# Startup of a fused attention and feed-forward kernel: loads of the first pair, order at the first tile's border

### Which function is being tuned?

```python
q_d = q.reshape(B, H, Sd, factor, D).mean(axis=3)      # k_d and v_d likewise, factor = 4
out_d = sm_attn(q_d, k_d, v_d)
out_up = np.repeat(out_d, factor, axis=2)
mask = np.abs(pos[:, None] - pos[None, :]) < factor
scores = scale * np.matmul(q, k.transpose(0, 1, 3, 2))
scores = np.where(mask, scores, -1000000000.0)
...
out_local = np.matmul(attn, v)
return (out_up + out_local).astype(np.float32)
...
h = x @ w_in                                            # layer 1
g = h * (1.0 / (1.0 + np.exp(-h)))
x = g @ w_out
h = x @ w_in                                            # layer 2
r = np.maximum(h, 0.0)
g = s * (r * r) + b
out = g @ w_out
```

### What was edited?

There are four parts. (1) The two loads of q rows of the first pair are issued by ScalarE instead of SyncE, which then issues only the pair's third load, k. (2) Unit 0's mask matmul and local scores wait for the loads, the cleared q tile and the cleared maxima; only its pooled score matmul waits for the pooled sums. The first `keep_warm` has 14 matmuls instead of 20, and VectorE's wait for the constants follows the first sums. (3) VectorE's edge mask (`set_edges`) is made in the middle of tile 0 instead of ahead of the first sums. (4) At the border, TensorE takes the transposes of unit 8 and the scores of unit 9 ahead of tile 0's first matmul instead of inside it, attends unit 8 at the 24th step of the tile's first slot instead of the 39th, and the transposes of unit 8 wait for one x sum fewer; VectorE normalises unit 8 ahead of splitting unit 7's x into its low part.

```diff
--- before.py
+++ after.py
@@ -87,14 +87,14 @@
-TRANS_AT, SCORES_AT, ATTEND_AT, LAST_ATTEND_AT = 9, 15, 38, 34
+TRANS_AT, SCORES_AT, ATTEND_AT, LAST_ATTEND_AT, FIRST_ATTEND_AT = 9, 15, 38, 34, 23
 PASSES = [(0, 0), (0, 1), (1, 0)]
-WARM_START, WARM_COPIES, WARM_FIRST_SOFTMAX, WARM_SOFTMAX = 20, 3, 16, 3
+WARM_START, WARM_COPIES, WARM_FIRST_SOFTMAX, WARM_SOFTMAX = 14, 3, 16, 3
 SUMS_ORDER = [("v", 0), ("qk", 1), ("v", 1), ("fill", 0), ("qk", 2), ("fill", 1), ("v", 2), ("fill", 2), ("qk", 3),
@@ -287,6 +287,7 @@
         x_high = sem("x_high")
         zeroed = sem("zeroed")
         scales_set = sem("scales_set")
+        maxima_cleared = sem("maxima_cleared")
         wst_in = [sem(f"stage_in_loaded_{i}") for i in range(WSLOTS)]
         wst_out = [sem(f"stage_out_loaded_{i}") for i in range(WSLOTS)]
@@ -388,7 +389,7 @@
                     if not (isinstance(half, int) and n < 4):
                         sp.wait_ge(scored, n - 2)
-                    for r in range(2):
+                    for r in range(2 if n else 0):
                         sp.dma_start(qk_f[r * D:(r + 1) * D, buf, r * HALF:(r + 1) * HALF],
                                      qk[batch, par, u + r, :, 0:HALF]).then_inc(qk_loaded[buf], 16)
                     sp.dma_start(qk_f[:, buf, 2 * HALF:], qk[batch, par, u:u + 2, :, HALF:].rearrange(
@@ -577,8 +578,13 @@
                     n, half, par, batch, u = w
                     buf, m = slots(n, half, u)
                     own = u % 2
+                    if k == (0 if n else SCORES - 1):
+                        pe.wait_ge(qkd_summed, m + 1)
                     if k == 0:
-                        pe.wait_ge(qkd_summed, m + 1)
+                        if n == 0:
+                            pe.wait_ge(q_cleared, 2)
+                            pe.wait_ge(qk_loaded[0], 48)
+                            pe.wait_ge(maxima_cleared, 2)
                         if not masked_by_pe(n):
                             pe.wait_ge(probs_ready, n)
                         elif n >= 2:
@@ -607,7 +613,7 @@
                             pe.wait_ge(x_summed, n)
                     elif k == 0:
                         pe.wait_ge(probs_ready, n + 1)
-                        if not startup(n):
+                        if n > H:
                             pe.wait_ge(x_summed, n)
                         elif n >= 2:
                             pe.wait_ge(x_summed, n - 1)
@@ -672,11 +678,11 @@
                 def small(h, u, k):
-                    if k == TRANS_AT:
+                    if k == TRANS_AT and u:
                         trans_unit(unit(h, u))
-                    if k == SCORES_AT:
+                    if k == SCORES_AT and u:
                         score_unit(unit(h, u + 1))
-                    if k == (ATTEND_AT if u < H - 1 else LAST_ATTEND_AT):
+                    if k == (LAST_ATTEND_AT if u == H - 1 else ATTEND_AT if u else FIRST_ATTEND_AT):
                         attend_unit(unit(h, u))
                 def turn(t, g):
@@ -798,6 +804,8 @@
                     attend_unit(unit(first, u))
                     if u < H - 1:
                         keep_warm(WARM_SOFTMAX)
+                trans_unit(unit(first, H))
+                score_unit(unit(first, H + 1))
                 tile1(0, 0, (1, 1, 0), fill=True, rows=False)
                 for t in range(1, N1 - 1):
                     tile1(t, t % 2, prepared(t))
@@ -1067,6 +1075,9 @@
                         if f >= LAG_OUT:
                             fill_out(1, f - LAG_OUT)
+                for r in range(2):
+                    sc.dma_start(qk_f[r * D:(r + 1) * D, 0, r * HALF:(r + 1) * HALF],
+                                 qk[0, 0, r, :, 0:HALF]).then_inc(qk_loaded[0], 16)
                 for u in range(-2, H):
                     first_slot(u)
                 tile0((1, 1, 0))
@@ -1225,13 +1236,10 @@
                     h = (0, 0, 0)
                     if u + 2 <= H:
                         maxima(unit(h, u + 2))
-                    if u < H - 1:
-                        if w := unit(h, u + 1):
-                            normalise(w)
+                    if w := unit(h, u + 1):
+                        normalise(w)
                     if w := unit(h, u):
                         evacuate(w)
-                    if u == H - 1:
-                        normalise(unit(h, H))
                 def first_sums():
@@ -1354,6 +1362,8 @@
                 def tile0(h):
                     for u in range(H):
                         slot(h, u, 0, True)
+                        if u == H // 2:
+                            set_edges()
                     evacuate(unit(h, H - 1))
@@ -1370,16 +1380,15 @@
                 ve.memset(o_down[0:1, 3:4], 0.0).then_inc(masked, H + 1)
                 ve.memset(o_down[0:1, 4:5], 0.0).then_inc(x1_ready, C)
                 for o in works:
-                    ve.memset(o.neg_max, 0.0)
+                    ve.memset(o.neg_max, 0.0).then_inc(maxima_cleared, 1)
                 ve.memset(o_down[0:1, 1:2], 0.0).then_inc(L[0].y_evac, C)
                 ve.memset(o_down[0:1, 2:3], 0.0).then_inc(L[1].y_evac, NJ2)
                 ve.wait_ge(L[0].g_ready, 2)
                 ve.wait_ge(L[1].y_evac, NJ2)
-                ve.wait_ge(consts, 2)
                 ve.wait_ge(scales_set, 1)
                 ve.wait_ge(masked, H + 1)
-                set_edges()
                 first_sums()
+                ve.wait_ge(consts, 2)
                 for u in range(-2, H):
                     first_slot(u)
                 tile0((1, 1, 0))
```

### Where does the old version spend its time?

One profiled execution on the slowest core, in us unless ns is written; L12 is line 12 of the kernel. 1 busy time (PEld: TensorE's weight loads), 2 busy tenths in 40 slices (PEclk: granted clock), 3 DMA queues, 4 the chain that ended last, 5 costly groups with the idle time before them and its releaser, 6 DMA issues.

```text
span 939.3 us, 15644 instructions
## 1 busy us (share of the span) xinstructions
PE 923.6 (98%) x5975; PEld 852.5 (91%) x5975; DVE 438.8 (47%) x909; ACT 372.5 (40%) x999; POOL 459.9 (49%) x444
## 2 busy tenths in 40 slices
PE   8999999799999999999999999999999999999998
PEld 8899999799999999999999988888888888888897
DVE  5577536647556466574655642233224222322232
ACT  5666443434544545435345632232224222322332
POOL 6677557959778688685652222213222222222222
PEclk9999999999999999999999999999999999999999
DMA  6655363343342522522006530011002000100000
GB/s 171 194 149 174 80 152 87 86 113 83 89 109 64 133 69 60 147 62 61 25 22 218 158 104 1 1 54 37 0 1 89 0 0 0 67 0 0 33 13 23
DMA packets 87170, 68.75 MB, mean 73 GB/s; under 512 B 38720, under 2 KB 73024, under 8 KB 87104
## 3 DMA queue, kind: packets, MB, share of 16 engines
q1 hardware_dynamic: 87104, 67.86, 26.6%
HBM read 52.76 MB, written 15.08 MB: 72 GB/s over the span
## 4 chain that ended last, share of the span: by engine, by line
PE 87%; DVE 4%; ACT 3%; POOL 3%; issue 1%; DMA 1%; SPq 0%; ACTq 0%; POOLq 0%; DVEq 0%
PE pH L815 21%; PE pY L830 21%; PE pH L758 17%; PE pY L763 16%; PE pS L593 3%; PE pS L596 1%; PE pO L657 1%; DVE w_in_hl L319 1%; POOL weighted L1521 1%; PE pO L643 1%; PE pO L619 1%; DVE w_out_hl L319 1%; POOL g_hl L319 1%; ACT w_in_hl L854 1%; POOL x_hl L319 1%
## 5 line engine op out<-in xcount | busy, mean ns | idle before, releaser
L319 POOL TENSOR_TENSOR g_hl<-act,g_hl 128x288 fp32r<-128x288 f32 (+2 forms) x208 | 200.5, 964 | 443.7 <-ACT g_hl L854 443.3
L763 PE MATMUL pY<-g_hl,w_out_hl 128*128 128x288 f32 x1536 | 236.9, 298 | 2.5 <-POOL g_hl L319 2.5
L758 PE MATMUL pH<-x_hl,w_in_hl 128*128 128x288 f32 x1518 | 230.4, 299 | 4.4 <-POOL x_hl L319 3.2
L758 PEld LDWEIGHTS pH<-x_hl,w_in_hl 128*128 128x128 f32 x1518 | 210.6, 189 | 5.4 <-issue 4.3
L763 PEld LDWEIGHTS pY<-g_hl,w_out_hl 128*128 128x128 f32 x1536 | 212.0, 188 | 3.4 <-POOL g_hl L319 3.4
L815 PE MATMUL pH<-x_hl,w_in_hl 128*128 128x512 f32 (+1 forms) x960 | 208.4, 368 | 0.0
L830 PE MATMUL pY<-w_out_hl,g_hl 128*128 128x512 f32 x864 | 207.8, 390 | 0.0
L815 PEld LDWEIGHTS pH<-x_hl,w_in_hl 128*128 128x128 f32 x960 | 169.0, 188 | 31.0
L830 PEld LDWEIGHTS pY<-w_out_hl,g_hl 128*128 128x128 f32 x864 | 161.3, 188 | 33.1 <-POOL g_hl L319 0.3
L1408 DVE TENSOR_TENSOR act<-act 128x512 f32<-128x512 f32 (+1 forms) x80 | 55.5, 694 | 270.6 <-ACT act L1091 270.6
L854 ACT ACTIVATE g_hl<-act 128x288 fp32r<-128x288 f32 (+2 forms) x208 | 103.9, 500 | 191.0 <-DVE act L1410 103.8
(11 more groups left out here) (141 smaller groups left out, 759.5 us busy)
## 6 DMA issues: line engine op xcount, KB each, us to landing
qk_f<-qk SPq DMA_DIRECT2D x32, 292.0 KB, 3.3
vd_f<-vp SPq DMA_DIRECT2D x64, 144.0 KB
stage_in<-w_in SPq DMA_DIRECT2D x32, 256.0 KB, 2.9
stage_out<-w_out SPq DMA_DIRECT2D x32, 256.0 KB, 2.9
v_loc<-vp SPq DMA_DIRECT2D x24, 240.0 KB, 5.0
score_bands<-act SPq DMA_DIRECT2D x48, 114.8 KB, 2.4
qk_f<-qk SPq DMA_DIRECT2D x64, 72.0 KB, 2.7
x_scratch<-y_sb SPq DMA_DIRECT2D x8, 576.0 KB, 3.7
```

The costliest lines, as they stand in the source:

```text
L319: eng.tensor_tensor(lo, full, hi.bitcast(F32), ALU.subtract).then_inc(signal, 1)
L758: last = pe.matmul(pH[:, f % 2, 0:T1], w_in[:, wp, c, f * P:(f + 1) * P], x1[:, par, mp, c, :], start=c + n == 0, stop=c == C - 1 and n == 2)
L763: last = pe.matmul(pY[:, c, 0:T1], w_out[:, wp, f, c * P:(c + 1) * P], g_hl[:, f % RING, mp, 0:T1], start=f + n == 0, stop=f == NF - 1 and ...
```

### How long did it take before?

| | before |
|---|---|
| median of 3 runs | 943.24 us (943.19 to 943.6) |
| time of the profiled execution | 941.09 us |
| its span in the profile | 939.3 us |
| TensorE (PE) busy | 923.6 us, 98% |
| TensorE weight loads (PEld) | 852.5 us, 91% |
| VectorE (DVE) busy | 438.8 us, 47% |
| ScalarE (ACT) busy | 372.5 us, 40% |
| GpSimd (POOL) busy | 459.9 us, 49% |
| mean granted TensorE clock | 0.996 of full speed |

### What was expected?

From the border on TensorE is busy almost without a gap, so time won in the startup (1.2 us) or at the border (2.9 us) should reach the end: 4.1 us less, 939.1 us, range 937.7 to 941.2.

### What happened to the run time?

The edit hardly moved the run time (-0.36%).

| | before | changed |
|---|---|---|
| median of 6 runs each | 943.42 us (942.92 to 944.63) | 939.69 us (938.4 to 942.29) |
| ratio, with 95% interval | | 0.9964 (0.9951 to 0.9977) |
| profiled execution, span | 941.09 us, 939.3 us | 939.28 us, 937.5 us |

The medians are 3.7 us apart. The ratio, 0.36% faster (0.23% to 0.49%), is estimated over all the runs and is not the quotient of the two medians. The two profiled executions are only 1.8 us apart, because that of before was a quick one (941.09 us, under all 6 timed ones). The traces show where time moves; the size is the medians' to say.

What follows compares the result with a forecast made beforehand.

Steps and rivals of the forecast that it cites:

- The border's sum: Border: 1.80 us of idle and 1.7 us of half clock go, a 0.6 us wait comes; 2.9 us gained.
- 1.8 us of idle TensorE: Border: TensorE's gaps of 1.08 us (low part of x) and 0.72 us (unit 8's probabilities) go, 1.80 us.
- 1.7 us of half clock: Border: 15 matmuls after the gaps return to full clock, 1.7 us gained if the drop follows the idle.
- a new wait of 0.6 us: Border: up block 3 waits for block 1's gate, which VectorE reaches only after unit 9's softmax; costs 0.6 us.
- The startup's term, 1.2 us: Startup: earlier landing and local scores beside the pooled sums give 1.35 us, taken as 1.2 us.
- Landing 0.6 us earlier: Startup: with one load of the first pair on SyncE and two on ScalarE, they land some 0.6 us earlier.
- Local scores beside the pooled sums, 0.75 us: Startup: mask matmul and local scores run beside the pooled sums, taking about 0.75 us off 1.17 us.
- the startup's sums as a risk: Startup: GpSimd's sums for the second pair may become the next wait; one reason to take 1.2 us, not 1.35.
- ScalarE's table load: Startup, slower case: the 1.28 us table load delays ScalarE's loads; with low clock and 3 us wait, about 944.0 us; slower 0.04.

Runs made afterwards that it cites:

- The startup part alone: The changed kernel's two-queue loads, early local scores, 14 warm-up matmuls and edge mask, border as in the kernel before: 942.31 us, ratio 0.999.
- the four variants with the same loads: Changed kernel with border undone (942.31 us), with 20 warm-up matmuls (940.09), with GpSimd's first v sum after VectorE's pooled sum (937.65), with both latter edits (939.08).

### Why the forecast time held and its startup step missed

**The main cause is the border.** TensorE no longer idles there, and its clock no longer falls behind the gaps. With the border part alone (unit 8's transposes and unit 9's scores ahead of the first tile) the kernel took 940.4 us against 943.0, 2.6 us less (1.1 to 3.3). The whole change brought 3.7 us (943.42 to 939.69). The forecast was 4.1 us, 2.9 at the border and 1.2 in the startup. That the time came within 0.6 us of it is in part luck: the startup gave less, and the traces of before and changed are only 1.8 us apart.

**The border's sum was right in the trace.** The forecast: 1.8 us of idle TensorE go, 1.7 us of half clock go with them, and a new wait of 0.6 us comes, 2.9 us in all. The traces show a border shorter by 2.87 us with the border part alone and by 2.31 + 0.57 = 2.88 in the changed kernel (a block of matmuls at 52.87 us against 55.18, with the startup 0.57 us later, 41.82 against 41.25). The new wait, for VectorE's gate behind unit 9's softmax, is 0.51 us. The half clock's share was 1.44 us, a little under the 1.7 forecast, so the three parts as measured make 2.73 of the 2.87 us.

**The half clock went with the idle gaps.** The granted clock was 0.50, the 1.2 GHz level, from 46 to 49 us, right behind idle times of 1.08 and 0.72 us. With the old order and the two gaps filled by 12 matmuls on zeros it stayed at 1.00, the 2.4 GHz level; the 15 matmuls behind them took 2.34 us instead of 3.78, and the kernel took 940.52 us against 943.0. The Trainium skill, in "TensorE: Matmul & The Clock Gate", Part 1: The HAM clock gate, says that the chip throttles TensorE by default and that activity releases it; the traces agree at this border, with 0.50 behind the gaps and 1.00 where matmuls filled them. Not every gap did it: in the kernel before, TensorE idled 1.37 us ahead of its first scores at 7.08 us, and these ran at full rate (six matmuls in 0.69 us).

**The executions of one kernel differ by their clock.** The kernel before took a mean of 941.14 us in its executions with 0.998 and 944.86 in those with 0.992. All 12 timed executions of the border part alone had a mean clock of 0.996 or more, against 13 of 29 before. At equal clock it gained about 1.3 us (at 0.996 a mean of 940.95 us in 8 runs against 942.29 in 9, at 0.998 939.89 in 4 against 941.14 in 4), near the 1.29 us of idle time saved (1.80 - 0.51); the rest of its 2.6 us goes with the clock. The profiled execution of before, with 0.996, is one of the better ones, which fits that the medians moved by more than the traces. Another drop lies where no part of the change reaches, around a wait of 2.9 us at the border to tile 2: from 170 to 200 us the clock is 0.94 in three of the eight traces and 0.89 in five.

**The startup's term, 1.2 us, was mis-sized, and the profiled execution shows it with the wrong sign.** The startup part alone took 942.31 us against 943.0: 0.7 us less, with an interval from 2.2 less to 0.3 more. Of its steps:

- *Landing 0.6 us earlier.* It was 0.21 us earlier (5.26 against 5.47), and it came between 5.34 and 5.66 us in the four variants with the same loads. The last load was issued 0.69 us earlier but took 3.9 to 4.3 us instead of 3.45: SyncE now issues the v rows at 1.21 us, and the DMA share from 3 to 5 us is 1.04 against 0.80. That this crowding is the reason fits but wasn't tested.
- *Local scores beside the pooled sums, 0.75 us.* Near that where nothing disturbs them: with 20 warm-up matmuls, and with GpSimd's first sum held back, the first maximum came 0.63 us behind the end of the pooled sum instead of 1.32, which is 0.69 us. With the earlier landing the first transposes came 0.77 and 0.84 us earlier than before.
- *What wasn't seen.* The v rows now land while VectorE makes the pooled sum. If GpSimd's addition starts first, VectorE's next one takes 1.57 or 1.41 us instead of 0.46, and in the changed kernel's trace the first transposes come 0.59 us later than before. With GpSimd held back until the pooled sum is done it took 0.46 us and the kernel 937.65 us (4 runs, 0.991 to 0.9955 of before; the changed kernel has 0.9951 to 0.9977, so a gain over it is not shown). The Trainium skill, in "SBUF — State Buffer", Who interferes with whom, says that a VectorE instruction with two SBUF inputs contends with a GpSimd instruction that reads SBUF. This addition is such a one and the traces agree, with 1.57 and 1.41 us beside GpSimd's and 0.46 apart.
- *The half rate.* TensorE's first scores in the changed kernel's trace ran at half rate (six matmuls in 1.22 us instead of 0.69). Beside the run with GpSimd held back, whose scores were at full rate, the first transposes are 1.43 us late: 0.96 of it is there when the pooled sum ends, 0.47 comes behind it, so the slow addition is not all of it. Why the rate was halved stays open: 14 warm-up matmuls gave the full rate in the other run.

The forecast did name the startup's sums as a risk, but as a next wait on GpSimd for the second pair; it was the pooled sum of the first. It also feared that ScalarE's table load would stand ahead of its loads and delay them. It did not: it started at 1.97 us, after both loads.

**Part of the lead is lost later.** The changed kernel's trace is 2.31 us ahead in tile 0 and 1.78 us ahead where TensorE resumes at the border to tile 2, behind 2.9 us of waiting for GpSimd's low part of x in both kernels. What ate the 0.5 us wasn't followed.

**Open.** How often the two additions meet in a plain execution isn't known, so the startup's 0.7 us can't be split. The time with 20 instead of 14 warm-up matmuls (940.09 us) is not different from the changed kernel's. Moving the edge mask was not tried by itself; between the pair's landing and VectorE's first sum lay 0.21 us before (5.47 to 5.68) and 0.12 us after (5.26 to 5.38), so it can be worth 0.09 us in these traces.

### What carries over to other kernels?

Where TensorE idles for a microsecond or two, look at the granted clock behind the gap: here it cost 1.44 us beside 1.80 us of gaps, and filling the gaps with independent matmuls moved the median by 2.5 us, where the better order moved it by 2.6. An earlier load also lets its consumer start earlier: ask which engine that is and what runs on its neighbour at that moment. Where the time of a kernel spreads over several microseconds, don't read the effect of one part from a single trace; run that part alone, take medians, and compare executions of equal mean clock.

### What did the runs show of the hardware that was not expected?

- An fp32 addition of VectorE on 128x290 elements took 0.46 us in six of the eight traces, and 1.57 and 1.41 us in the two where GpSimd's addition had started first; it ended 0.32 and 0.33 us after GpSimd's.
- The first matmuls may run at half rate where the view of windows has a clock of 1.00: six matmuls of 102 columns took 1.22 us from 5.84 us in the changed kernel and 0.69 us at the same place in its variants. The durations of the matmuls tell the rate there.
- Issuing a transfer 0.69 us earlier, and from a second queue, brought at most 0.21 us at its landing; in one trace it landed 0.19 us later.
- In all eight traces the granted clock fell around a TensorE wait of 2.9 us at the same place, to a mean of 0.94 or of 0.89 over 30 us, though no edit touched that place.
